# The first dense layer of seven of eight experts as seven chained products of quarter matrices, on one Trainium2 core

## The chip, the cores and the metric

One core of one Trainium2 chip (trn2). The metric is device time in microseconds (us) of the whole program, the median of a few runs. Engines: TensorE (PE; PEld is its weight load), VectorE (DVE), ScalarE (ACT), GpSimd (POOL) and SyncE (SP), which issues the transfers.

## What is computed

Linear attention with exponential features gives 2304 tokens of 512 features (`_attn_ref`, not shown). Then come two layers of eight experts. The change is in the dense one, where every expert sees every token:

```python
N, D, E, F = x.shape[0], 512, 8, 1024
P = sinkhorn(np.exp(logits - logits.max()))
out = np.zeros((N, D), dtype=np.float32)
for e in range(E):
    h = np.maximum(x @ w1[e], 0.0)
    ye = h @ w2[e]
    out += P[:, e:e + 1] * ye
```

`_moe2_ref` then normalises these rows, picks one expert for each row and runs two more layers on the rows of each expert.

## The kernel before, in words

The program has three stages. Attention runs to about 235 us, the dense experts to about 1760 us, the routed experts to the end. Everything is written out engine by engine, each engine's instructions in a fixed order, with waits on semaphores between them. There is no planner. The eight experts are one body for expert 0 and 1, a loop of three turns with two experts each, and one body for 6 and 7 (`experts`).

Numbers are kept as two f16 parts, high and low, and a product takes three matmuls (high x high, high x low, low x high). A block is 384 tokens, six to an expert. `hidden` (L655) makes 128 of the 1024 hidden features for a block: 4 chunks of the 512 inputs x 3 parts = 12 matmuls, the 128x128 weight tile stationary and the 384 tokens moving (L668), into one of four banks of PSUM. `output` (L674) makes 128 tokens of the second layer: 8 chunks x 3 parts = 24 matmuls of 512 columns (L687), the tokens stationary. PE works one block ahead: while it makes the eight hidden pieces of block n+1 it puts the three outputs of block n between them (`dense`, L749).

ACT (`hidden_rows`, L968) reads each hidden piece twice through the relu: as f32 into `tbuf` and as the high f16 part into `hbuf`. DVE (`hidden_lo`, L1265) subtracts to get the low part. `accumulate` (L1301, DVE) adds an output, times the token's weight, to `acc`.

Weights come as f32 (`load_raw`, L362, one buffer `raw`). Each matrix is a job: DVE finds the largest value in four pieces (`largest`, L1142), POOL takes the maximum across partitions, DVE makes a scale (`weight_scale`, L1153), ACT cuts four high parts (`cut_hi`, L926, 1024 elements each) and DVE four low parts (`cut_lo`, L1161). An expert has four jobs: w1 and w2 of the next expert ("A"), and w1 and w2 of the routed layer ("B"), which go through `stage` back to memory for the third stage. The next matrix is loaded only when the last piece of the one before has been cut (`wlo_done`).

At the start PE makes the hidden pieces of block 0, with the gate logits (L791) and the transposed expert embedding (L797, which waits for `emb_norms`, L1256) between them. The first output waits for all four cuts of w2 of expert 0. At the end the rows of `acc` are turned and their logits made (`turn_rows`, `row_logits`); the routing work on them is done for the first 15 rows inside the last block (18 rows of 128 tokens in all) and for the last three behind it.

```python
for c in range(KC):
    for sw, sx in ((0, 0), (0, 1), (1, 0)):
        last = pe.matmul(o, ring[:, slot, sw, FF * c + 128 * j:FF * c + 128 * j + 128],
                         xT[:, sx, c, BLK * blk:BLK * blk + BLK],
                         start=(n == 0), stop=(n == 3 * KC - 1))
```

## Time and profile before

| what | value |
|---|---|
| median of 3 runs | 2067.52 us (2063.56, 2067.52, 2069.84) |
| the profiled execution | its span is 2062.7 us; no time of its own is listed beside it |
| PE busy | 2032.3 us, 99% of the span |
| DVE, ACT, POOL busy | 1008.4, 696.3, 174.8 us |
| L668, first dense layer, 4608 matmuls of 384 columns | 774.4 us busy |
| L687, second dense layer, 3456 matmuls of 512 columns | 769.6 us busy |

The mean duration of a matmul on the page is its latency; matmuls overlap, so what one costs in a row of them is the distance from start to start. The span runs from the first to the last instruction of one execution, and the time of a run is some microseconds more.

### The profile page before, as it was taken

Reading aid. Unit: us, or ns where it says so; the run is one execution under the profiler, and the core shown is the slowest. Engines: PE = TensorE matmul, PEld = TensorE weight load, DVE = VectorE, ACT = ScalarE, POOL = GpSimd, SP = SyncE. Lnnn points to the kernel's source line nnn. Section 1 sums busy time; section 2 is a strip of 40 time slices with the busy share of each in tenths; the row PEclk is TensorE's granted clock in tenths of the full one; section 3 lists DMA queues with packets and bytes.
Section 4 is the critical chain, followed back from the end, with each engine's and each line's share of the span. In section 5 each row is a group of like instructions: output and inputs, shape, how many; then the busy total and the mean of one; then the engine's idle time right before and its main releaser. Section 6 shows DMA issues by size and latency. Waiting matters only on the chain.

```text
span 2062.7 us, 31690 instructions
## 1 busy us (share of the span) xinstructions
PE 2032.3 (99%) x12658; PEld 1206.2 (58%) x12658; DVE 1008.4 (49%) x1606; ACT 696.3 (34%) x1372; POOL 174.8 (8%) x179
## 2 busy tenths in 40 slices
PE   7999999999999999999999999999999999899998
PEld 6888755555555555555555555555555565566775
DVE  6888855544444444444444444444444433644433
ACT  6666533333333333232333333333323332222221
POOL 0753300000000000000000000000000000211110
PEclk9999999999999999999999999999999999899999
DMA  7222111221122112212211221221122240731600
GB/s 215 65 63 65 47 63 61 82 82 41 41 82 82 42 55 99 93 41 82 83 41 42 82 82 42 93 103 51 41 82 82 82 184 21 277 142 45 272 26 8
DMA packets 93247, 169.38 MB, mean 82 GB/s; under 512 B 60454, under 2 KB 60582, under 8 KB 89776
## 3 DMA queue, kind: packets, MB, share of 16 engines
q1 hardware_dynamic: 89104, 157.92, 21.7%
...
## 4 chain that ended last, share of the span: by engine, by line
PE 96%; DVE 1%; DMA 1%; SPq 1%; issue 0%; ACT 0%; POOL 0%; POOLq 0%; DVEq 0%
PE ps L668 36%; PE ps L687 36%; PE ps L869 6%; PE ps L853 4%; PE ps L612 3%; PE ps L627 3%; PE ps L855 2%; PE ps L591 2%; PE ps L600 1%; DMA arena<-in_k_dram 1%; PE ps L576 1%; PE ps L732 1%; PE ps L824 1%; PE ps L702 0%; SPq L360 0%
## 5 line engine op out<-in xcount | busy, mean ns | idle before, releaser
L668 PE MATMUL ps<-arena 128*128 128x384 f16 x4608 | 774.4, 326 | 0.4 <-issue 0.4
L687 PE MATMUL ps<-arena 128*128 128x512 f16 x3456 | 769.6, 379 | 0.0
L668 PEld LDWEIGHTS ps<-arena 128*128 128x128 f16 x4608 | 450.4, 98 | 312.3 <-issue 0.8
L687 PEld LDWEIGHTS ps<-arena 128*128 128x128 f16 x3456 | 338.1, 98 | 391.1 <-DVE arena L1164 0.2
L973 ACT ACTIVATE arena<-ps 128x384 f32<-128x384 f32 x384 | 188.5, 491 | 1019.5 <-PE ps L668 1015.5
L1268 DVE TENSOR_TENSOR arena<-arena 128x384 f16<-128x384 f32 x384 | 214.0, 557 | 312.8 <-ACT arena L977 311.7
L1323 DVE SCALAR_TENSOR_TENSOR arena<-ps,wt,arena 128x512 f32<-128x512 f32 x126 | 94.5, 750 | 435.2 <-PE ps L687 435.0
L977 ACT ACTIVATE arena<-ps 128x384 f16<-128x384 f32 x384 | 186.0, 484 | 0.0
L1148 DVE TENSOR_REDUCE wg<-arena 128x1 f32<-128x1024 f32 x128 | 154.8, 1211 | 28.6 <-DMA arena<-in_moe_w_dram 28.5
L1164 DVE SCALAR_TENSOR_TENSOR arena<-arena,wsc 128x1024 f16<-128x1024 f32 x124 | 158.3, 1277 | 0.8 <-ACT arena L939 0.6
L939 ACT ACTIVATE arena<-arena,wsc 128x1024 f16<-128x1024 f32 x124 | 142.6, 1150 | 1.9 <-DVE wsc L1095 1.9
L853 PE MATMUL ps<-arena 128*128 128x256 f16 x800 | 134.8, 273 | 1.1 <-DVE arena L1559 1.1
L869 PE MATMUL ps<-arena 128*128 x600 | 133.4, 379 | 0.0
L855 PE MATMUL ps<-arena 128*128 128x128 f16 x800 | 133.4, 219 | 0.0
L467 POOL PARTITION_ALL_REDUCE wm<-wg x32 | 12.2, 382 | 1296.2 <-DVE wg L1148 1296.2
L869 PEld LDWEIGHTS ps<-arena 128*128 128x128 f16 x600 | 58.7, 98 | 65.4
L1056 ACT ACTIVATE arena<-ps 128x512 f32<-128x512 f32 x50 | 29.9, 597 | 186.4 <-PE ps L855 186.4
L853 PEld LDWEIGHTS ps<-arena 128*128 x800 | 78.3, 98 | 13.4 <-issue 2.0
L1559 DVE SCALAR_TENSOR_TENSOR arena<-ps,arena 128x512 f32<-128x512 f32 x50 | 34.6, 691 | 98.6 <-ACT arena L1056 98.6
L855 PEld LDWEIGHTS ps<-arena 128*128 x800 | 78.3, 98 | 2.7
L612 PE MATMUL ps<-arena 128*128 128x128 f32 x640 | 74.9, 277 | 0.1
L612 PEld LDWEIGHTS ps<-arena 128*128 128x128 f32 x640 | 73.5, 194 | 0.3 <-ACT arena L904 0.3
...
## 6 DMA issues: line engine op xcount, KB each, us to landing
...
```

The costliest lines, as they stand in the source:

```text
L612: last = pe.matmul(KV_PS[:, 128 * (2 * x + s):128 * (2 * x + s) + 128], kp[:, par, s, MID * x + n, :], vone[:, par, (MID + 1) * x + n, :], ...
L668: last = pe.matmul(o, ring[:, slot, sw, FF * c + 128 * j:FF * c + 128 * j + 128], xT[:, sx, c, BLK * blk:BLK * blk + BLK], start=(n == 0), ...
L687: last = pe.matmul(ps[:, Y_PS + tt, :], hbuf[:, blk % 2, sh, f, 128 * tt:128 * tt + 128], ring[:, slot, 2 + sw, D * f:D * f + D], start=(n ...
L853: pe.matmul(o, w[j, c, 0], x2T[:, u, :, c, :], start=(c == 0), stop=(c == KC - 1), skip_group_check=True)
L855: last = pe.matmul(o[:, 0, :], w[j, c, 1], x2T[:, u, 0, c, :], start=False, stop=(c == KC - 1), skip_group_check=True)
L869: last = pe.matmul(ps[:, 5 + u, :], h2[:, u, sh, f, :], w[f, sw], start=(n == 0), stop=(n == 3 * FC - 1))
L939: act.activation(dst[:, WPC * k:WPC * k + WPC], raw[:, WPC * k:WPC * k + WPC], ACT.Copy, scale=wsc[:, 3:4]).then_inc(whi_done, 1)
L973: act.activation(tbuf[:, j % 2, :], ps[:, j % 4, 0:BLK], ACT.Relu, scale=2.0 ** -HDOWN)
L977: act.activation(hbuf[:, blk % 2, 0, j, :], ps[:, j % 4, 0:BLK], ACT.Relu, scale=2.0 ** -HDOWN)\
L1148: ins = dve.tensor_reduce(wg[:, k:k + 1], raw[:, WPC * k:WPC * k + WPC], AX, ALU.max, apply_absolute_value=True)
L1164: dve.scalar_tensor_tensor(out=d[:, 1, :], in0=raw[:, WPC * k:WPC * k + WPC], scalar=wsc[:, 3:4], in1=d[:, 0, :], op0=ALU.mult, op1=ALU.su ...
L1268: dve.tensor_tensor(hbuf[:, blk % 2, 1, j, :], tbuf[:, j % 2, :], hbuf[:, blk % 2, 0, j, :], ALU.subtract)\
```

## The change

Experts 1 to 7 make the first layer by the Strassen scheme in the variant with fifteen sums. The 512 inputs and the 1024 hidden features are halved, and so are the block's tokens (now 256, nine blocks to an expert): a block's first layer would be eight quarter products of 128 tokens x 256 inputs x 512 features, and seven products of sums and differences of quarters do the same. Each product is 4 groups of 128 features x 2 chunks x 3 parts = 24 matmuls of 128 columns. Three of PSUM's banks 0 to 3 hold a block's products: one bank is a chain on which products 1, 6, 7 and 4 accumulate one after another, one takes 5 and then 3, one takes 2. Between two products of the chain ACT reads the bank into `sums` (`read_part`), and DVE adds other products to it (`join`); relu and cutting follow (`relu_sum`, `joined_lo`, `relu_chain`, `chain_lo`). PE's order in a block is 1, 5, half an output; 2, 6, half; 3, 7, half; 4, half.

The four sums of token quarters are made once, by POOL, ACT and DVE during expert 0, and stored; each block's quarters and sums (3584 columns of f16, 0.9 MB) are then loaded by ACT's queue into one of three buffers, three blocks ahead. The four sums of weight quarters are made by POOL in `raw`, so that w1 is cut in seven pieces instead of four. Expert 0 keeps the plain layer in blocks of 256. Jobs start at given blocks and their maxima, scales and cuts at given steps. `stage` has two small buffers. The routing work behind the dense stage is for the last four rows instead of three, and `row_gates` of the early rows stands behind the last accumulate.

```diff
-BLK = 384
+BLK = 256
...
+        PRODUCTS = {1: ("A11", 0), 5: ("S1", 3), 2: ("A12", 2), 6: ("S2", 5), 3: ("S4", 1), 7: ("S3", 4), 4: ("A22", 6)}
+        ORDER = {0: (1, 5), 1: (2, 6), 2: (3, 7), 3: (4,)}
+        CHAINS = (0, 1, 2), (3, 2, 1)
...
+            def product(e, blk, ub, p, slot, odd):
...
+                if p in (6, 3, 7):
+                    pe.wait_ge(part_read, 3 * n + {6: 1, 3: 2, 7: 3}[p])
+                if p == 4:
+                    pe.wait_ge(c_done, 3 * n + 3)
+                o = {1: chain, 6: chain, 7: chain, 4: chain, 5: crossed, 3: crossed, 2: single}[p]
...
+                for a in range(4):
+                    m = 0
+                    for c in range(2):
+                        for sw, sx in ((0, 0), (0, 1), (1, 0)):
+                            at = x0 + step * sx + 128 * c
+                            last = pe.matmul(o[:, 128 * a:128 * a + 128], wq[slot][:, k, sw, c, 128 * a:128 * a + 128],
+                                             xb[:, blk % 3, at:at + 128], start=(a == 0 and m == 0 and p in (1, 5, 2)), stop=(m == 5),
+                                             skip_group_check=True)
...
+            def read_part(ub, i, p, odd):
...
+                act.wait_ge(prod_done, 7 * n + p)
+                act.wait_ge(hlo_done, STEPS * (ub - 1) + (1, 3, 2)[i])
+                act.activation(sums[:, i, :], ps[:, bank, :], ACT.Copy, scale=2.0 ** -HDX).then_inc(part_read, 1)
...
+            def products_read(ub, blk, k, odd, more):
+                if k == 0:
+                    read_part(ub, 0, 1, odd)
+                    read_part(ub, 1, 2, odd)
+                if k == 1:
+                    relu_sum(ub, 0, 1, 0, 0, odd)
+                    read_part(ub, 2, 4, odd)
+                if k == 2:
+                    relu_sum(ub, 2, 2, 0, 4, odd)
+                    relu_sum(ub, 1, 3, 1, 4, odd)
+                if k == 3:
+                    relu_chain(ub, odd)
...
+            def join(ub, i, p, bank, part):
...
+                dve.wait_ge(prod_done, 7 * n + p)
+                dve.wait_ge(part_read, 3 * n + part)
+                dve.scalar_tensor_tensor(out=sums[:, i, :], in0=ps[:, bank, :], scalar=2.0 ** -HDX, in1=sums[:, i, :],
+                                         op0=ALU.mult, op1=ALU.add).then_inc(c_done, 1)
...
+            def products_joined(ub, k, odd):
+                chain, crossed, single = CHAINS[1 - odd]
+                if k == 1:
+                    join(ub, 0, 3, single, 1)
+                    joined_lo(ub, 0, 1, 0, 0, odd)
+                if k == 2:
+                    join(ub, 2, 5, crossed, 3)
+                    join(ub, 1, 6, chain, 2)
+                if k == 3:
+                    joined_lo(ub, 2, 2, 0, 4, odd)
+                    joined_lo(ub, 1, 3, 1, 4, odd)
```

In `read_part` and `join` the third number counts products in PE's order (1, 5, 2, 6, 3, 7, 4).

The order of PE at the start of the dense stretch. L668 and L803 are the hidden pieces before and now, L791 and L955 the gate logits, L797 and L961 the transposed embedding, L687 and L867 the outputs. Before:

```order
L668 MATMUL ps<-arena 128x384 [waits hhi_done]
L668 MATMUL ps<-arena 128x384 x11
L791 MATMUL ps<-gate_w,arena 128x8 x36
L797 MATMUL ps<-ident,emb_sb 128x8 [waits emb_chain]
L797 MATMUL ps<-ident,emb_sb 128x8 x3
L668 MATMUL ps<-arena 128x384 [waits hhi_done]
L668 MATMUL ps<-arena 128x384 x11
L668 MATMUL ps<-arena 128x384 [waits hhi_done]
L668 MATMUL ps<-arena 128x384 x11
L687 MATMUL ps<-arena 128x512 [waits hlo_done,wlo_done]
L687 MATMUL ps<-arena 128x512 x23
```

Now:

```order
L803 MATMUL ps<-arena 128x2x128 [waits wlo_done,xsplit_done]
L803 MATMUL ps<-arena 128x2x128 x23
L803 MATMUL ps<-arena 128x2x128 [waits den_ready,num_ready]
L803 MATMUL ps<-arena 128x2x128 x71
L955 MATMUL ps<-gate_w,arena 128x8 [waits gate_cut,last_split,xsplit_done]
L955 MATMUL ps<-gate_w,arena 128x8 x215
L961 MATMUL ps<-ident,emb_sb 128x8 [waits emb_chain]
L961 MATMUL ps<-ident,emb_sb 128x8 x3
L803 MATMUL ps<-arena 128x2x128 [waits hhi_done]
L803 MATMUL ps<-arena 128x2x128 x23
L867 MATMUL ps<-arena 128x512 [waits hlo_done,wlo_done]
```

The logits now stand in one row behind the whole first block, the transposition behind them, and 24 matmuls of 256 columns instead of 24 of 384 lie between it and the first output.

The order of DVE behind the embedding's norm at the start. L1268 and L1546 are low halves, L1157 to L1095 and L1426 to L1364 the weight scale, L1164 and L1440 the cuts of w2. Before:

```order
L1157 TENSOR_REDUCE wsc<-wm 128x1 [waits whi_done,wall_done,emb_chain]
L1091 TENSOR_SCALAR winv<-wsc 128x1 [waits wscale_done]
L1093 TENSOR_SCALAR winv<-winv 128x1 [waits wscale_done]
L1095 RECIPROCAL wsc<-winv 128x1 [waits wscale_done]
L1268 TENSOR_TENSOR arena<-arena 128x384 [waits hhi_done,wscale_done]
L1164 SCALAR_TENSOR_TENSOR arena<-arena,wsc 128x1024 [waits whi_done]
L1268 TENSOR_TENSOR arena<-arena 128x384 [waits hhi_done]
L1164 SCALAR_TENSOR_TENSOR arena<-arena,wsc 128x1024 [waits whi_done]
L1268 TENSOR_TENSOR arena<-arena 128x384 [waits hhi_done]
L1164 SCALAR_TENSOR_TENSOR arena<-arena,wsc 128x1024 [waits whi_done]
L1268 TENSOR_TENSOR arena<-arena 128x384 [waits hhi_done]
L1164 SCALAR_TENSOR_TENSOR arena<-arena,wsc 128x1024 [waits whi_done]
```

Now:

```order
L1426 TENSOR_REDUCE wsc<-wm 128x1 [waits whi_done,wall_done,emb_chain]
L1360 TENSOR_SCALAR winv<-wsc 128x1 [waits wscale_done]
L1362 TENSOR_SCALAR winv<-winv 128x1 [waits wscale_done]
L1364 RECIPROCAL wsc<-winv 128x1 [waits wscale_done]
L1546 TENSOR_TENSOR arena<-arena 128x2x256 [waits hhi_done,wscale_done]
L1440 SCALAR_TENSOR_TENSOR arena<-arena,wsc 128x1024 [waits whi_done] x4
L1807 COPY embT<-ps 128x32 [waits embT_done]
L1808 SCALAR_TENSOR_TENSOR ce<-winv,xsc 128x1
L1546 TENSOR_TENSOR arena<-arena 128x2x256 [waits hhi_done]
```

The four cuts stand in one row behind the last low half, instead of one behind each of four.

The order of PE in one block of expert 1, from product 2 to product 4 (all L840), the halves of an output being L867; nothing of the kind stood there before, where every hidden piece waited for `hhi_done` alone:

```order
L840 MATMUL ps<-arena 128x128 [waits c_done]
L840 MATMUL ps<-arena 128x128 x23
L840 MATMUL ps<-arena 128x128 [waits part_read]
L840 MATMUL ps<-arena 128x128 x23
L867 MATMUL ps<-arena 128x512 x12
L840 MATMUL ps<-arena 128x128 [waits part_read]
L840 MATMUL ps<-arena 128x128 x23
L840 MATMUL ps<-arena 128x128 [waits part_read]
L840 MATMUL ps<-arena 128x128 x23
L867 MATMUL ps<-arena 128x512 [waits yacc_done,hlo_done]
L867 MATMUL ps<-arena 128x512 x11
L840 MATMUL ps<-arena 128x128 [waits c_done]
```

The product behind the last half output shown waits for `c_done`, DVE's join. That join on DVE in the same block (L1553 is `join`, L1559 and L1564 low parts, L1623 `accumulate` with L1620 ahead of it, L1440 a cut):

```order
L1440 SCALAR_TENSOR_TENSOR arena<-arena,wsc 128x1024 [waits whi_done] x3
L1553 SCALAR_TENSOR_TENSOR arena<-ps,arena 128x512 [waits part_read,prod_done]
L1559 SCALAR_TENSOR_TENSOR arena<-arena 128x512 [waits hhi_done]
L1620 TENSOR_SCALAR arena<-arena,P 128x512
L1623 SCALAR_TENSOR_TENSOR arena<-ps,wt,arena 128x512 [waits y_done,resc_done]
L1553 SCALAR_TENSOR_TENSOR arena<-ps,arena 128x512 [waits part_read,prod_done] x2
L1559 SCALAR_TENSOR_TENSOR arena<-arena 128x512 [waits hhi_done] x2
L1564 TENSOR_TENSOR arena<-arena 128x512 [waits hhi_done]
```

The two joins of the third step stand behind an `accumulate` and, in this block, behind three cuts earlier in the block.

## Rows read from the trace of the kernel before

**Rows 1.** The page: the span, and the chain that ended last, by engine and line.
```profile
span 2062.7 us, 31690 instructions
...
PE 96%; DVE 1%; DMA 1%; SPq 1%; issue 0%; ACT 0%; POOL 0%; POOLq 0%; DVEq 0%
PE ps L668 36%; PE ps L687 36%; PE ps L869 6%; PE ps L853 4%; PE ps L612 3%; PE ps L627 3%; PE ps L855 2%; PE ps L591 2%; PE ps L600 1%; DMA arena<-in_k_dram 1%; PE ps L576 1%; PE ps L732 1%; PE ps L824 1%; PE ps L702 0%; SPq L360 0%
```

**Rows 2.** Windows, one expert: us, busy (xcount) of each engine, PEclk, DMA share, GB/s.
```profile
639.00:826.00 187.00, 187.00 (x1011) 98.72 (x1009) 80.19 (x118) 58.33 (x112) 1.49 (x4) 1.00 0.18 68
```

**Rows 3.** Timeline, PE, dense stretch: start us, us, engine, line, operation, tiles, shape, xcount.
```profile
1014.01 6.01 PE L668 MATMUL ps<-arena 128*128 128x384 f16 x36
...
1019.86 5.34 PE L687 MATMUL ps<-arena 128*128 128x512 f16 x24
...
1025.04 4.06 PE L668 MATMUL ps<-arena 128*128 128x384 f16 x24
```

**Rows 4.** Timeline, PE and PEld, the later stage; 14 such pairs lie between first and last.
```profile
1854.47 0.27 PE L853 MATMUL ps<-arena 128*128 128x256 f16 x1
...
1854.58 0.22 PE L855 MATMUL ps<-arena 128*128 128x128 f16 x1
1854.58 0.10 PEld L853 LDWEIGHTS ps<-arena 128*128 x1
1854.63 0.27 PE L853 MATMUL ps<-arena 128*128 128x256 f16 x1
...
1856.78 0.27 PE L853 MATMUL ps<-arena 128*128 128x256 f16 x1
```

**Rows 5.** The chain that ended last, in order of time: the gate logits.
```profile
245.43 1.48 PE ps L791 x60
```

**Rows 6.** Timeline, PE and DVE, the start of the dense stretch.
```profile
235.38 10.04 PE L668 MATMUL ps<-arena 128*128 128x384 f16 x60
...
243.25 0.25 DVE L1209 SCALAR_TENSOR_TENSOR gate_w<-gate_raw,gsc,gate_w 128x32 f16<-128x32 f32 x1
...
251.56 0.53 DVE L1262 TENSOR_SCALAR emb_sb<-emb_sb,emb_n 8x512 f32<-8x512 f32 x1
...
259.47 1.28 DVE L1164 SCALAR_TENSOR_TENSOR arena<-arena,wsc 128x1024 f16<-128x1024 f32 x1
...
260.85 5.34 PE L687 MATMUL ps<-arena 128*128 128x512 f16 x24
```

**Rows 7.** Groups by line and shape: line, engine, operation, xcount | busy us, mean ns.
```profile
L985 ACT ACTIVATE arena<-ps 128x512 f32<-128x512 f32 x18 | 10.8, 601 | 7.7 <-PE ps L702 7.7
...
L939 ACT ACTIVATE arena<-arena,wsc 128x1024 f16<-128x1024 f32 x124 | 142.6, 1150 | 1.9 <-DVE wsc L1095 1.9
...
L1323 DVE SCALAR_TENSOR_TENSOR arena<-ps,wt,arena 128x512 f32<-128x512 f32 x126 | 94.5, 750 | 435.2 <-PE ps L687 435.0
...
L1148 DVE TENSOR_REDUCE wg<-arena 128x1 f32<-128x1024 f32 x128 | 154.8, 1211 | 28.6 <-DMA arena<-in_moe_w_dram 28.5
...
L476 POOL TENSOR_TENSOR arena<-arena 128x1024 f16<-128x1024 f32 x4 | 8.5, 2133 | 0.3
```

**Rows 8.** PE's idle time before a row, from the timeline, and the window behind it.
```profile
1774.62 0.66 PE L809 MATMUL ps<-arena 128*128 128x25 bf16 x18 [3.91 <-DVE arena L1507]
...
1775.00:1780.00 5.00, 5.00 (x25) 2.15 (x21) 3.42 (x12) 0.82 (x2) 3.78 (x5) 0.50 0.62 185
```

**Rows 9.** Timeline, SP's queue and DVE: a raw weight load and its first reader.
```profile
1008.32 0.38 SPq L365 DMA_DIRECT2D arena<-in_moe_w_dram  x1
...
1020.51 1.22 DVE L1148 TENSOR_REDUCE wg<-arena 128x1 f32<-128x1024 f32 x1 [2.89 <-DMA arena<-in_moe_w_dram]
```

**Rows 10.** Timeline, DVE, the end: first and last of nine gate operations; a wait.
```profile
1757.46 0.28 DVE L1378 TENSOR_REDUCE rs<-arena 128x15 f32<-128x120 f32 x1
...
1759.35 0.21 DVE L1386 TENSOR_TENSOR entry<-rs,entry 128x15 bf16<-128x15 f32 x1
...
1762.84 0.18 DVE L1340 TENSOR_REDUCE rs<-ps 128x3 f32<-128x24 f32 x1 [1.76 <-PE ps L732]
```

763 lines of the change are left out of this document (503 added, 260 removed).

## The prediction

> **What bounds the kernel now.** The page first: the span is 2062.7 us, and the chain that ended last is TensorE for 96% of it, 36% for the first dense layer (L668), 36% for the second (L687) [rows 1]. Then the table of windows for one whole expert of the middle: 187 us in which PE is busy all 187, DVE 80, ACT 58, at full clock [rows 2]. So in the dense stretch only TensorE's own instructions count, and the other engines have room as long as nothing that PE waits for is late. Third, the order of time on PE: 36 matmuls of 384 columns take 1019.86 - 1014.01 = 5.85 us, so 162.5 ns each; 24 of 512 columns take 1025.04 - 1019.86 = 5.18 us, 215.8 ns each [rows 3]. Per expert 576 x 162.5 + 432 x 215.8 = 93.6 + 93.2 = 186.8 us, which is the measured period: the waits between groups cost nothing.
>
> **The price of a 128-column matmul.** Seven experts now send 128 tokens at a time past each 128x128 weight tile. From the two sizes above a column costs (215.8 - 162.5) / 128 = 0.416 ns, and 2.5 ns come on top of each matmul; so 256 columns should take 109.2 ns and 128 columns 55.8. The later stage has just this pair, with a weight load each: 14 pairs from 1854.47 to 1856.78 take 165.0 ns a pair, and within a pair the 128-column matmul (L855) is followed by the next one after 0.05 to 0.06 us [rows 4]. Each load starts with the matmul before it. The load's own floor shows in the gate logits: 60 matmuls of 8 columns, a fresh 128x128 load for each, take 1.48 us, 24.7 ns apiece [rows 5]. A load therefore fits behind a 128-column matmul twice over. No row has many 128-column f16 matmuls in a run. The bounds are 55.8 ns (load hidden) and 55.8 + 24.7 = 80.5 ns (load in series); I take 55.8, because L855, which has the same size and type and a load before and behind it, runs at it.
>
> The Trainium skill says otherwise ("TensorE: Matmul & The Clock Gate", section "Back-to-back issue gap"): sustained pairs of load and matmul take about 81 ns at 128 columns, against 56 in isolation. By the page an expert's first layer would be 1512 x 81 = 122.5 us, an estimate, and the change a loss; rows 4 contradict it for a single small matmul between two larger ones.
>
> **The sum, against the profiled span of 2062.7 us** (the three runs are 2063.6 to 2069.8, median 2067.5, 4.8 above it; I carry that distance over).
>
> 1. Seven experts. Removed: 576 x 162.5 = 93.6 us. Added: 9 blocks x 7 products x 24 matmuls = 1512 x 55.8 = 84.4 us. Gain 9.2 us each, 64.6 in all. The second layer keeps its 432 matmuls of 512 columns: nothing. An eighth of the work goes, but 2.5 ns for each of 936 more matmuls takes 2.3 us of 11.5 back.
>
> 2. The first expert keeps the plain layer, in blocks of 256: 864 x 109.2 = 94.3 us against 93.6, +0.7.
>
> 3. The start, where cover is lost. Before, PE began at 235.4 and had done 120 matmuls of 384 columns and the gate logits when it reached its first output at 260.85; the last cut of w2, which that output needs, had ended at 260.75: no wait, with 0.1 us to spare [rows 6]. Now PE has 96 matmuls of 109.2 ns (to 245.9) and 216 logits (to 251.2); then it wants the transposed embedding. DVE is free at 243.5 [rows 6] and has, in its queue's order: one low half (512 elements, 0.7, a little under L1323's 0.75 [rows 7]), the four maxima of w2 at 1.2 (to 249.1), the square, two more low halves, the second after ACT's root and relu (to 251.9), the embedding's norm (1.1, to 253.0; before it ended at 252.1 [rows 6]), the weight scale (0.8), a low half, then four cuts of 1.28 [rows 6] behind ACT's first of 1.15 [rows 7]: to about 260.2. So PE idles about 1.8 us, does 0.3 and 2.6 us of work, idles some 4 us more, and starts its first output at 260.2, with 120 x 109.2 = 13.1 us of hidden-layer work done instead of 19.5. Loss (19.5 - 13.1) - (260.85 - 260.2) = 5.8 us.
>
> 4. The clock behind that idle. In the later stage PE idled 3.91 us before 1774.62, and in the 5 us from 1775 the granted clock was 0.50, 1.2 GHz [rows 8]. Bounds: nothing, or some 7 us at half rate, 3.5 us. Nearest row: 5 us at 0.50, so 2.5 us. +2.5.
>
> 5. Between the products nothing, and these are the covers. A product is 24 x 55.8 = 1.34 us, half an output 12 x 215.8 = 2.59; a block is 7 x 1.34 + 4 x 2.59 = 19.7 us. ACT reads a product (0.60) and DVE joins it (0.75) [rows 7]. Product 6 waits for the read of product 1, 5.3 us earlier; ACT has at most two weight cuts (2 x 1.15) ahead of that read. Product 7 waits for the read of 1+6, and that stands on ACT behind the first joined sum, so behind DVE's join of product 2: 0.75 + 0.6 + 0.6 = 2.0 us after product 2, with 5.3 there. The shortest cover is product 4's: it waits for DVE's join of product 6, which may start only when product 7 is done, and between lies one half output, 2.59 us, against 0.75 plus hand-over: 1.6 us to spare. DVE does the accumulate and the other join just ahead of it, both of which can start earlier. DVE's 80 us an expert [rows 2] grow to about 102 (45 for nine blocks of seven operations of about 0.72, less 27 for the 48 low halves, 4 for three more cuts), 11.4 of 19.7 us a block. A gap of 1 us in each of 63 blocks would cost 63 us, so this is where the forecast is soft: lower bound 0, upper bound in my range 20 us (0.3 us a block); I take 0, since PE showed no wait of this kind before [rows 2].
>
> 6. Loads. A raw matrix issued at 1008.32 was read from at 1020.51 [rows 9], 12.2 us. Now a job's last cut falls at about 11.3 us into a block; the next job's maxima begin in the next block at about 11.3 + 12.2 - 19.7 = 3.8 us and last 4 x 1.21; DVE reaches its first join at 8.6 instead of 6.8, ACT has read 1+6 by 10.6, and product 7 comes at 11.9. Covered, by 1.3 us; about 3 us without such a load. The token parts (0.9 MB a block, issued by ACT two blocks ahead) and POOL's weight sums (four of about 2.1 us, its row for 1024 elements [rows 7]) have a block or more of time. With POOL's 24 token sums in the first expert (about 1.6 us each by the same row) nothing is due within 5 us either. 0.
>
> 7. The end. Four rows of tokens instead of three are left over, and the nine small DVE operations of `row_gates` move behind the last accumulate. They took 2.1 us, and in that place DVE waited 1.76 us for PE [rows 10]. 0, bounds -1 and +2.
>
> Sum: -64.6 + 0.7 + 5.8 + 2.5 = -55.6: span 2007.1, time **2012**.
>
> **The rivals.** (a) Some queue is late in some blocks: DVE in blocks with cuts or late loads. For it: 1.3 to 1.6 us of room is little; against it: in the plain blocks nothing but joins stands there. 0.2 to 0.7 us per block gives 13 to 44 us: 2025 to 2056. (b) Slower: the weight load doesn't hide in a run of 128-column matmuls. It decides in `product`'s inner loop: 1512 x 7 x 24.7 ns = 261 us more, so about 2273. The point from which it decides is near: 55.6 us over 10584 matmuls is 5.3 ns, so at 61.1 ns each the gain is gone. Against it rows 4 and 5, for it only that no run of them is in the trace. (c) Slower by the queue: if DVE's join came 2 us later than product 4 in every block, 126 us: 2138; it decides from 0.9 us of idle per block, that is a join 2.5 us later than I have it. Rows 2 and 7 speak against it. (d) The gain doesn't come, because waits just eat it: within 6 us of before.
>
> **Numbers.** A measurement of this kernel tells a change from none at about 0.3%, 6 us. Forecast 0.68 (2003 to 2022), (a) 0.17, (b) 0.05, (c) 0.06, (d) 0.04. The range 2002 to 2040 holds the forecast and most of (a). Faster 0.85, same 0.04, slower 0.11.
>
> **What would show it.** In the changed profile: 24 matmuls of `product` in 1.34 us; an expert's period of 177.6 us; idle on PE of about 2 and 4 us between 250 and 261 and then a stretch at 1.2 GHz; DVE near 100 us busy per expert. The prediction is wrong if PE shows idle before the matmuls of products 6, 7 or 4 in every block, or if a run of products is spaced over 61 ns.

## The result, and the profile after

The changed kernel takes **2043.73 us** (median of four, 2039.45 to 2045.38), the kernel before 2065.88 us in the same comparison: a ratio of 0.9889, 95% interval 0.9873 to 0.9905. It is 1.1% faster, by 22 us. The forecast was 2012 with a range of 2002 to 2040: the sign was right, the gain well under half of what was forecast, and the time lies above the range. The profiled execution took 2045.38 us with a span of 2043.3; the sum had come to a span of 2007.1, so 36.2 us are to be found.

The page of the changed kernel: the span, PE's busy time, the chain that ended last by engine, and PE's two groups of the dense stage. They answer to [rows 1].

```profile
span 2043.3 us, 46309 instructions
...
PE 1981.6 (97%) x19498; PEld 1434.8 (70%) x19498; DVE 1198.9 (59%) x1733; ACT 728.1 (36%) x1214; POOL 298.5 (15%) x261
...
PE 86%; issue 4%; DVE 4%; DMA 3%; POOL 2%; ACT 1%; SPq 1%; POOLq 0%; ACTq 0%; DVEq 0%
...
L867 PE MATMUL ps<-arena 128*128 128x512 f16 x3456 | 799.1, 381 | 24.1 <-DVE arena L1546 24.1
...
L840 PE MATMUL ps<-arena 128*128 128x128 f16 x10584 | 632.6, 219 | 3.9 <-issue 2.5
```

The chain has 10 points less of PE than before; issue, DVE, DMA and POOL have them. L867 (the second dense layer) is the only group of PE with idle time of any size, 24.1 us, all of it ended by DVE's L1546. That is `hidden_lo`, which only expert 0 uses. L840 (the products) idles 3.9 us over 10584 matmuls.

PE's order of time in the middle of a run of products (start, duration, instructions); it answers to [rows 3].

```profile
640.99 2.85 PE L840 MATMUL ps<-arena 128*128 128x128 f16 x48
643.67 2.75 PE L867 MATMUL ps<-arena 128*128 128x512 f16 x12
```

48 matmuls of 128 columns and the next output begin 643.67 - 640.99 = 2.68 us apart: 55.8 ns each, 56.0 as the mean over all 10332 neighbours. The forecast had 55.8. Three of the six periods between the starts of experts are 177.66 us, where the forecast had 177.6; the others are 178.15, 178.34 and 180.37. From expert 7's first product to the end it is 0.7 us more than forecast. So the seven experts do what the sum said. The loss lies elsewhere: the forecast has 166.6 us between the first output and the first product (164.1 of matmuls and 2.5 of slow clock), the trace 195.7. The 36.2 us are thus 29.1 in this stretch, 4.2 in the six periods, 0.7 behind them, and 2.8 by which the first hidden step starts later, less 0.6 between that step and the first output.

PE's order of time from the gate logits to the first product, cut to the rows with a wait and a few neighbours (the bracket is the idle time ahead of the row, and what ended it). It answers to [rows 6].

```profile
255.59 1.76 PE L955 MATMUL ps<-gate_w,arena 128*128 128x8 f16 x60 [2.82 <-issue]
...
257.80 4.73 PE L803 MATMUL ps<-arena 128*128 128x256 f16 x24
262.37 2.75 PE L867 MATMUL ps<-arena 128*128 128x512 f16 x12
...
303.49 2.78 PE L803 MATMUL ps<-arena 128*128 128x256 f16 x24
318.08 5.30 PE L867 MATMUL ps<-arena 128*128 128x512 f16 x12 [11.80 <-DVE arena L1546]
...
344.99 5.30 PE L867 MATMUL ps<-arena 128*128 128x512 f16 x12 [3.36 <-DVE arena L1546]
...
375.15 4.08 PE L867 MATMUL ps<-arena 128*128 128x512 f16 x12 [6.42 <-DVE arena L1546]
...
458.06 2.12 PE L840 MATMUL ps<-arena 128*128 128x128 f16 x35
```

Five waits for L1546 (285.26 with 1.89 us and 418.99 with 0.67 are not shown) add up to 24.1 us. Twelve output matmuls take 5.30 us instead of 2.75 behind two of them (after 11.80 and 3.36 us of idle), and 4.08 behind a third: the granted clock is 0.50, the 1.2 GHz level, from 318.0 to 323.2 and again from 345.0 to 350.0. What is left of the stretch, 195.7 - 164.1 - 24.1 = 7.5 us, is nearly all this clock: 2.55 + 2.55 + 1.33 in these rows, the rest in their neighbours.

What DVE and POOL do around the longest wait (PE stands from 306.3 to 318.08). First POOL, then DVE:

```profile
274.00 6.88 POOL L615 TENSOR_TENSOR arena<-arena 128x768 f32<-128x768 f16 x4 [8.94 <-issue]
280.96 3.70 POOL L621 TENSOR_TENSOR arena<-arena 128x768 f32<-128x768 f32 x2
290.70 0.39 POOL L555 PARTITION_ALL_REDUCE wm<-wg  x1 [6.04 <-issue]
298.35 4.87 POOL L621 TENSOR_TENSOR arena<-arena 128x768 f32<-128x768 f32 x2 [7.26 <-issue]
...
313.15 0.43 POOL L555 PARTITION_ALL_REDUCE sk<-sk  x1 [6.03 <-issue]
```

```profile
291.12 0.16 DVE L1426 TENSOR_REDUCE wsc<-wm 128x1 f32<-128x4 f32 x1 [5.92 <-POOL wm L555]
...
299.26 2.30 DVE L1546 TENSOR_TENSOR arena<-arena 128x512 f16<-128x512 f32 x1
...
305.56 3.84 DVE L1440 SCALAR_TENSOR_TENSOR arena<-arena,wsc 128x1024 f16<-128x1024 f32 x2
309.33 0.68 DVE L1546 TENSOR_TENSOR arena<-arena 128x512 f16<-128x512 f32 x1
313.61 0.17 DVE L1595 TENSOR_SCALAR sk<-sk 128x8 f32<-128x8 f32 x1 [3.61 <-POOL sk L555]
...
317.34 0.68 DVE L1546 TENSOR_TENSOR arena<-arena 128x512 f16<-128x512 f32 x1
```

Two things in these rows are not in the forecast. POOL sits idle about 6 us with the releaser "issue" ahead of each all-reduce that follows a tensor operation, and 7 to 9 us ahead of each tensor operation that follows an all-reduce; DVE stands 5.92 us before `wm` and 3.61 us before `sk`. And L1546, one operation of 128x512, takes 2.30 us at 299.26 and 0.68 at 309.33; L1440 (1.28 us alone) takes 3.84 for two. The fastest, median and slowest of L1546 in expert 0, and of an operation of the same width that reads PSUM:

```profile
L1546 DVE TENSOR_TENSOR arena<-arena x32: 676/691/2839, 263.7 to 456.8; 128x512 f16<-128x512 f32 x32
```

```profile
L1608 DVE TENSOR_SCALAR arena<-ps,ce x15: 742/744/752, 282.4 to 453.9; 128x512 f32<-128x512 f32 x15
```

A third candidate stands on ACT: its cuts of expert 0's second-layer weights wait for the stores of two small buffers, in four waits of 5.0 to 11.2 us (27.7 us). The questions for the runs: is the loss POOL's changes of kind (theory A), ACT's waits for stores (B), or POOL's tensor operations holding DVE's own (C)?

### The profile page after: what moved, and what is told of

Same layout as the page of the kernel before. It is cut to its first block, busy times and chain, and to the rows that moved or that the text cites. A ratio compares the mean times of both kernels' runs of the same rounds, so it can differ in the third digit from the quotient of the medians.

```text
span 2043.3 us, 46309 instructions
## 1 busy us (share of the span) xinstructions
PE 1981.6 (97%) x19498; PEld 1434.8 (70%) x19498; DVE 1198.9 (59%) x1733; ACT 728.1 (36%) x1214; POOL 298.5 (15%) x261
## 4 chain that ended last, share of the span: by engine, by line
PE 86%; issue 4%; DVE 4%; DMA 3%; POOL 2%; ACT 1%; SPq 1%; POOLq 0%; ACTq 0%; DVEq 0%
PE ps L867 33%; PE ps L840 28%; PE ps L1033 6%; PE ps L1017 4%; PE ps L744 3%; PE ps L759 3%; PE ps L1019 2%; PE ps L723 2%; PE ps L803 1%; DMA split_weights<-arena 1%; PE ps L732 1%; POOL arena L615 1%; POOL arena L621 1%; DMA arena<-in_k_dram 1%; DMA arena<-in_moe_w_dram 1%
## 5 line engine op out<-in xcount | busy, mean ns | idle before, releaser
L867 PE MATMUL ps<-arena 128*128 128x512 f16 x3456 | 799.1, 381 | 24.1 <-DVE arena L1546 24.1
L840 PEld LDWEIGHTS ps<-arena 128*128 128x128 f16 x10584 | 612.0, 98 | 64.1 <-issue 3.0
L840 PE MATMUL ps<-arena 128*128 128x128 f16 x10584 | 632.6, 219 | 3.9 <-issue 2.5
L867 PEld LDWEIGHTS ps<-arena 128*128 128x128 f16 x3456 | 329.4, 99 | 370.4 <-DVE arena L1546 25.5
L1170 ACT ACTIVATE arena<-arena 128x512 f16<-128x512 f32 x189 | 119.0, 630 | 510.5 <-DVE arena L1553 510.5
L1440 DVE SCALAR_TENSOR_TENSOR arena<-arena,wsc 128x1024 f16<-128x1024 f32 x145 | 190.7, 1338 | 68.7 <-ACT arena L1097 64.6
L1553 DVE SCALAR_TENSOR_TENSOR arena<-ps,arena 128x512 f32<-128x512 f32 x189 | 130.5, 691 | 159.1 <-PE ps L840 158.6
L1559 DVE SCALAR_TENSOR_TENSOR arena<-arena 128x512 f16<-128x512 f32 x189 | 134.7, 726 | 51.3 <-ACT arena L1170 46.8
L1162 ACT ACTIVATE arena<-ps 128x512 f32<-128x512 f32 x189 | 110.1, 591 | 146.1 <-PE ps L840 146.1
L1623 DVE SCALAR_TENSOR_TENSOR arena<-ps,wt,arena 128x512 f32<-128x512 f32 x126 | 94.4, 750 | 110.0 <-PE ps L867 109.8
L1017 PE MATMUL ps<-arena 128*128 128x256 f16 x800 | 134.8, 273 | 1.3 <-DVE arena L1894 1.1
L1019 PE MATMUL ps<-arena 128*128 128x128 f16 x800 | 133.4, 219 | 0.0
L1564 DVE TENSOR_TENSOR arena<-arena 128x512 f16<-128x512 f32 x63 | 50.7, 804 | 128.0 <-ACT arena L1179 128.0
L1097 ACT ACTIVATE arena<-arena,wsc 128x1024 f16<-128x1024 f32 x64 | 71.6, 1142 | 124.2 <-DMA split_weights<-arena 107.5
L1033 PEld LDWEIGHTS ps<-arena 128*128 128x128 f16 x600 | 58.7, 98 | 65.4
L803 PE MATMUL ps<-arena 128*128 128x256 f16 x864 | 101.9, 276 | 0.0
L803 PEld LDWEIGHTS ps<-arena 128*128 128x128 f16 x864 | 85.7, 99 | 18.3 <-issue 1.1
L1325 ACT ACTIVATE arena<-ps 128x512 f32<-128x512 f32 x50 | 29.8, 597 | 186.4 <-PE ps L1019 186.4
L1894 DVE SCALAR_TENSOR_TENSOR arena<-ps,arena 128x512 f32<-128x512 f32 x50 | 34.6, 691 | 98.6 <-ACT arena L1325 98.6
```

The lines of the kernel that those rows point to most:

```text
L803: last = pe.matmul(o[:, :, a, :], w1_first[:, sw, FF * c + 128 * j:FF * c + 128 * j + 128], xT[:, 2 * blk:2 * blk + 2, sx, c, :], start=(n ...
L840: last = pe.matmul(o[:, 128 * a:128 * a + 128], wq[slot][:, k, sw, c, 128 * a:128 * a + 128], xb[:, blk % 3, at:at + 128], start=(a == 0 a ...
L867: last = pe.matmul(ps[:, Y_PS + tt, :], hbuf[:, odd, sh, tt, f, :], w2[slot][:, sw, D * f:D * f + D], start=(f == 0 and (sh, sw) == (0, 0) ...
L1017: pe.matmul(o, w[j, c, 0], x2T[:, u, :, c, :], start=(c == 0), stop=(c == KC - 1), skip_group_check=True)
L1019: last = pe.matmul(o[:, 0, :], w[j, c, 1], x2T[:, u, 0, c, :], start=False, stop=(c == KC - 1), skip_group_check=True)
L1033: last = pe.matmul(ps[:, 5 + u, :], h2[:, u, sh, f, :], w[f, sw], start=(n == 0), stop=(n == 3 * FC - 1))
```

## The experiments

All were compared with the kernel before on the same chip. Kernels 1, 2, 5, 9, 10 and 13 leave work out or use wrong operands; they are there to tell causes apart, and only the others compute what the reference asks for. The edits are shortened: statements that have lines of their own share one here, `...` stands for what is left out, and remarks behind `#` are added. "Idle" is PE's idle time before output matmuls in expert 0, "stretch" the time from its first output to the first product, both from the profiled execution.

| kernel | us, median | ratio to before, 95% | idle, us | stretch, us |
|---|---|---|---|---|
| changed kernel | 2043.73 | 0.9873 to 0.9905 | 24.1 | 195.7 |
| 1 no token sums | 2020.43 | 0.9764 to 0.9796 | 6.2 | 172.8 |
| 2 no Sinkhorn all-reduces | 2046.13 | 0.9895 to 0.9928 | 28.6 | 197.1 |
| 3 four store buffers | 2040.03 | 0.9862 to 0.9895 | 22.6 | 191.1 |
| 4 logits in bursts | 2042.89 | 0.9878 to 0.9911 | 21.7 | 194.1 |
| 5 small token sums | 2022.33 | 0.9774 to 0.9807 | 6.5 | 173.0 |
| 6 sums on DVE | 2031.80 | 0.9799 to 0.9846 | 13.0 | 184.3 |
| 7 sums on DVE, four buffers | 2019.78 | 0.9763 to 0.9796 | 6.8 | 174.0 |
| 8 as 7, other start | 2019.48 | 0.9754 to 0.9787 | 6.5 | 176.4 |
| 9 no waits for POOL | 2041.29 | 0.9862 to 0.9895 | 22.5 | 194.6 |
| 10 fills for sums | 2023.62 | 0.9776 to 0.9808 | 7.7 | 174.0 |
| 11 as 7, later jobs | 2021.61 | 0.9766 to 0.9798 | 7.3 | 174.7 |
| 12 as 11, other start | 2017.74 | 0.9750 to 0.9783 | 6.8 | 170.2 |
| 13 as 9, four buffers | 2036.06 | 0.9846 to 0.9876 | 18.0 | 186.9 |
| 14 as 12, weight sums later | 2009.39 | 0.9712 to 0.9738 | 1.7 | 163.4 |

(In 12 and 14 one hidden step more, 2.6 us, lies ahead of the first output.)

### 1. No token sums

```diff
-  ... [(q, "xsum", q) for q in range(12)] + ...
-  act.activation(xcut[:, :, X_SUM[i], 0, :], xsum[:, g % 2, i, :, :], ACT.Copy)
+  act.activation(xcut[:, :, X_SUM[i], 0, :], token_piece(g, i), ACT.Copy)
...
+  def token_piece(g, i): return xT...[:, SB * g:SB * g + SB, h, 0, c0:c0 + 256]
```

> Leaves the 24 token sums out (ACT and DVE cut the tokens themselves instead, so four of the seven products get wrong operands); GpSimd is left with its all-reduces and one set of weight sums in expert 0. Theory A (each change of GpSimd between an all-reduce and a tensor operation costs 6 to 9 us, and VectorE waits in its own order behind the late all-reduces): the waits of VectorE for wm and sk in expert 0 go, TensorE's idle time before the output matmuls of expert 0 falls from 24.1 us to under 4, first output to first product falls from 195.7 us to under 170, time 2012 to 2018 us. Theory B (ScalarE waits for the stores of two small buffers, 27.7 us in four waits): these waits stay, TensorE's idle time stays at 10 us or more, time 2026 us or more.

Measured 2020.43 us, 23.3 us less than the changed kernel. The idle time is 6.2 us, between the two expectations, so something other than the sums holds the rest. The windows of both stretches (us; busy time of PE, PEld, DVE, ACT, POOL, with instructions; granted clock, DMA share, GB/s), the changed kernel first:

```profile
262.37:458.06 195.69, 171.55 (x1130) 111.72 (x1128) 116.29 (x176) 61.85 (x95) 62.01 (x40) 0.93 0.28 100
```

```profile
262.24:435.07 172.83, 166.62 (x1129) 110.62 (x1128) 97.08 (x175) 62.19 (x95) 18.47 (x16) 0.99 0.32 114
```

DVE is busy 19.2 us less without the sums, though none of its operations was taken out; about 6.6 of it is that its subtraction now reads f16 tokens (12 operations of 0.55 us in place of 0.95 and more), so not all of the 23.3 us need be the sums'. The clock is 0.99 where it was 0.93.

### 2. No Sinkhorn all-reduces

```diff
-  [(SK0 + 4 * r + 0.5, "sum", r) for r in range(8)] +
-  dve.wait_ge(sk_all, r + 2)
-  ... dve.tensor_scalar(sk[:, 48:56], sk[:, 8:16], 1e-9, None, ALU.add)
+  dve.wait_ge(sk_red, r + 2)
+  ... dve.tensor_scalar(sk[:, 48:56], sk[:, 16:24], 1e-9, None, ALU.add)
```

> Leaves the eight all-reduces of the Sinkhorn rounds out (each partition goes on with its own sum, so the gates are wrong); GpSimd keeps its 24 token sums and the all-reduces of the weight jobs. Theory A: two thirds of the changes of kind go, VectorE's waits for sk (3.6 and 2.2 us) with them, its wait of 5.9 us for wm stays; TensorE's idle time in expert 0 falls to 5 to 14 us, time 2022 to 2034 us. Theory C (tensor operations of GpSimd slow VectorE's own, 0.7 to 2.8 us for the same subtraction): as many tensor operations, so the idle time stays at 18 us or more, time 2038 us or more.

Measured 2046.13 us and 28.6 us idle: theory A falls in this form, theory C's number comes. Without the changes between, POOL's sums run back to back, and DVE is slow over all of them. DVE in the stretch in which PE stands longest (L1439 is 1.28 us alone, L1545 0.69):

```profile
294.05 2.83 DVE L1439 SCALAR_TENSOR_TENSOR arena<-arena,wsc 128x1024 f16<-128x1024 f32 x1
296.80 2.29 DVE L1545 TENSOR_TENSOR arena<-arena 128x512 f16<-128x512 f32 x1
...
302.93 5.22 DVE L1439 SCALAR_TENSOR_TENSOR arena<-arena,wsc 128x1024 f16<-128x1024 f32 x2
```

### 3. Four store buffers

```diff
+  stage_x = view(O_SLOT + SLOT_B + 4 * N * D // 128, 2 * 2 * 1024, f16)...
+  def stage_of(e, g): return (stage, stage_x)[g // 2 if ... e == 0 else 0][:, g % 2]
-  if due(4 * e + 2 * m + g // 2):
-      act.wait_ge(stage_out[g % 2], 16 * (4 * e + 2 * m + g // 2))
+  if isinstance(e, int) and e == 0:
+      if m == 1: act.wait_ge(stage_out[g % 2], 16 * 2)
+  elif due(...): ...
```

> Expert 0's two jobs for the second expert layer get four store buffers where there were two, so ScalarE has no store to wait for within a job; GpSimd's order is as it was. Theory B: ScalarE's waits for split_weights in expert 0 (27.7 us) go and TensorE's idle time falls from 24.1 us to under 8, time 2018 to 2027 us. Theory A: VectorE still stands before wm and sk, and the idle time stays at 15 us or more, time 2034 us or more. A value between says that both are links of one chain.

Measured 2040.03 us, 22.6 us idle. ACT no longer waits for a store of weights in expert 0, and PE idles almost as long: B alone is not the cause. Theory A's number came, as theory C's would have; kernel 2 is against A. DVE's waits for `wm` and `sk` are as long as before (5.9, 4.8, 2.9, 2.8, 5.7 us).

### 4. Gate logits in bursts

```diff
-  hidden(0, STEPS - 1); ... for t in range(NT): (logits of tile t)
+  hidden(0, STEPS - 1, (0,)); gate_logits(0, 5); hidden(0, STEPS - 1, (1,)); gate_logits(5, 10)
+  hidden(1, 0, (0,)); gate_logits(10, 15); hidden(1, 0, (1,)); last = gate_logits(15, NT)
```

> The 216 gate-logit matmuls in three bursts of 60 and one of 36 between halves of hidden steps, and the first hidden step of block 1 ahead of the last burst. If the idle 2.8 us in the row of gate-logit matmuls come from their being many in a row, they go, and the half clock behind them (2.0 us) with them. Theory of the cover: the first output waits for the cut of the second layer's weights, which ends at 262.0 us in the changed kernel and is not touched; TensorE then idles 3 to 5 us before it, and the time stays within 2 us of 2043.7. Rival: the gap was the end of it, the first output comes 4 to 5 us earlier, time 2038 to 2040 us.

Measured 2042.89 us: the theory of the cover holds. The gap in the gate logits shrinks from 2.82 to 0.60 us, and PE then waits 4.16 us for the last cut (DVE L1453) and does its first twelve outputs in 4.16 us. The time is the same in another place.

### 5. Small token sums

```diff
-  pool.tensor_tensor(a[:, i, :, :], x_odd[:, k0:k0 + SB, h, 0, c0:c0 + 256], x_odd[... 1, c0:c0 + 256], ALU.add)
+  pool.tensor_tensor(a[:, i, :, 0:8], x_odd[:, k0:k0 + SB, h, 0, c0:c0 + 8], x_odd[... 1, c0:c0 + 8], ALU.add)
```

> GpSimd issues its 24 token sums in the same places, but each over 3 x 8 columns of 768, and ScalarE and VectorE wait for them as before but cut the tokens themselves (four of the seven products get wrong operands). All changes of GpSimd between an all-reduce and a tensor operation stay, with their 6 to 9 us; its tensor operations no longer last 1.6 to 2.2 us each. Theory A (the changes): VectorE's waits for wm and sk stay at 4 to 6 us, TensorE idles 14 us or more in expert 0, time 2030 to 2044 us. Theory C (the 41 us of GpSimd tensor operations hold VectorE's own up): VectorE's waits for wm and sk shrink, since the requests no longer stand behind 14 us of sums, TensorE idles under 10 us, time 2018 to 2026 us.

Measured 2022.33 us, 6.5 us idle: within 2 us of the kernel without any sums. All changes of kind are still there. POOL, same columns as above:

```profile
272.45 1.24 POOL L619 TENSOR_TENSOR arena<-arena 128x24 f32<-128x24 f16 x4 [9.13 <-issue]
...
280.26 0.39 POOL L559 PARTITION_ALL_REDUCE wm<-wg  x1 [5.95 <-issue]
287.50 1.75 POOL L625 TENSOR_TENSOR arena<-arena 128x24 f32<-128x24 f32 x2 [6.85 <-issue]
```

9.13 us ahead of the first sum, 5.95 ahead of the all-reduce, 6.85 back again, as in the changed kernel; yet DVE waits 1.08 us for that `wm`, not 5.92, because the request no longer stands behind 10.7 us of sums (274.00 to 284.66 in the changed kernel). So the changes of kind by themselves cost next to nothing here. What remained to tell apart is whether the long sums do harm by making all-reduces late (C2) or by slowing DVE (C1).

### 9 and 13. No waits for POOL, with two and four store buffers

```diff
-  across(wm[:, :], wg[:, :], RMAX, wmax_done, todo[m][0] + 1, wall_done)
+  pool.wait_ge(wmax_done, todo[m][0] + 1); pool.sem_inc(wall_done, 1)
...
-  dve.wait_ge(wall_done, n + 1)
-  dve.tensor_reduce(wsc[:, 0:1], wm[:, :], AX, ALU.max)...
+  own = isinstance(n, int) and 2 <= n <= 5                   # expert 0's four jobs
+  if own: dve.wait_ge(wmax_done, n + 1)
+  else: dve.wait_ge(wall_done, n + 1)
+  dve.tensor_reduce(wsc[:, 0:1], (wg if own else wm)[:, :], AX, ALU.max)...
```

(The edit of kernel 2 is in both, that of kernel 3 in 13.)

> The 24 token sums stay on GpSimd at their full size; everything in expert 0 for which VectorE waited on GpSimd is left out (the eight Sinkhorn all-reduces and the four all-reduces of weight maxima; each partition goes on with its own value, so gates and weights are wrong). Theory C1 (GpSimd's tensor operations slow VectorE's own while they run, and that alone makes hidden_lo late): VectorE's subtraction of 128x512 still takes up to 2.3 us, TensorE idles 14 us or more in expert 0, time 2030 us or more. Theory C2 (the all-reduces come late because they stand behind the long sums): TensorE idles under 9 us, as without token sums, time 2018 to 2026 us.

> Token sums at full size on GpSimd; no all-reduce of expert 0 is waited for (left out, as in the run without waits for GpSimd), and four store buffers. If the slow VectorE is enough by itself, TensorE still idles 12 us or more in expert 0 and the time is 2028 us or more. If it needs ScalarE's waits for stores as a second link, idle falls to 4 to 9 us, time 2016 to 2024 us.

Measured 2041.29 us with 22.5 us idle, and 2036.06 us with 18.0. Past the first maximum DVE waits for no all-reduce in expert 0 any more, ACT in 13 for no store of weights, and most of the loss is still there: C1 is enough by itself. PE's two longest waits and the window of the stretch in kernel 9:

```profile
313.18 4.32 PE L867 MATMUL ps<-arena 128*128 128x512 f16 x12 [9.10 <-DVE arena L1550]
...
345.51 5.21 PE L867 MATMUL ps<-arena 128*128 128x512 f16 x12 [9.76 <-DVE arena L1550]
```

```profile
260.89:455.49 194.60, 172.16 (x1129) 112.01 (x1128) 123.10 (x175) 61.98 (x95) 57.88 (x29) 0.93 0.28 101
```

DVE is busy 123.1 us. The same operations take some 102 in kernel 7, with the sums on DVE (124.2 busy, less 22.3 for the 24 sums): POOL's sums lengthen DVE's operations by about 21 us. In the changed kernel they do it by some 12.6 us only (the 19.2 under kernel 1, less 6.6): without all-reduces between them the sums run closer together, so kernels 9 and 13 take one harm away and add to the other. How it looks in a row, DVE in kernel 13, one piece of the queue ahead of PE's wait of 8.25 us at 311.74:

```profile
292.05 1.94 DVE L1580 TENSOR_TENSOR arena<-arena 128x768 f16<-128x768 f32 x1
293.91 2.66 DVE L1452 SCALAR_TENSOR_TENSOR arena<-arena,wsc 128x1024 f16<-128x1024 f32 x1
296.50 2.29 DVE L1558 TENSOR_TENSOR arena<-arena 128x512 f16<-128x512 f32 x1
298.71 2.56 DVE L1580 TENSOR_TENSOR arena<-arena 128x768 f16<-128x768 f32 x1
301.20 5.57 DVE L1452 SCALAR_TENSOR_TENSOR arena<-arena,wsc 128x1024 f16<-128x1024 f32 x2
```

Alone these are 0.95, 1.28, 0.69, 0.95 and 2.48 (for two): 6.35 us of work takes 14.72 us (292.05 to 306.77). No row has a wait; DVE is late because each operation is long.

### 10. Fills for sums

```diff
-  pool.tensor_tensor(a[:, dst, :, :], a[:, p, :, :], a[:, q, :, :], op).then_inc(xs_sum, 1)
+  pool.memset(a.rearrange("p i k n -> p (i k n)")[:, 0:1760], 0.0).then_inc(xs_sum, 1)
```

> In the place of each token sum GpSimd fills 128 x 1760 words with zero (some 1.8 us by the fill of 128 x 512 in 0.52 us), which reads nothing; ScalarE and VectorE wait for them as before but cut the tokens themselves (wrong operands). Theory C2 (lateness): VectorE waits 4 to 6 us for wm and sk as in the changed kernel, TensorE idles 12 us or more, time 2030 us or more. Theory C1 (a slower VectorE): if the fills leave VectorE's own durations alone (0.69 us for 128x512), TensorE idles 6 to 11 us and the time is 2018 to 2028 us; if VectorE is slow beside fills too, this run does not tell the two apart.

Measured 2023.62 us, 7.7 us idle. POOL is busy 56 us in the stretch, nearly the 62 of the changed kernel, and PE hardly notices. POOL and, beside its fills at 282.26, DVE's L1551:

```profile
278.70 0.38 POOL L559 PARTITION_ALL_REDUCE wm<-wg  x1 [5.34 <-DVE wg L1422]
278.94 3.26 POOL L626 MEMSET arena<- 128x1760 f32 x2
282.26 3.19 POOL L621 MEMSET arena<- 128x1760 f32 x2
```

```profile
283.73 0.69 DVE L1551 TENSOR_TENSOR arena<-arena 128x512 f16<-128x512 f32 x1 [2.38 <-ACT arena L1157]
```

The subtraction takes its 0.69 us beside a fill, here and in the eight other rows of its kind. The run says nothing on lateness after all: a fill follows an all-reduce, and an all-reduce a fill, without the idle of 6 to 9 us, so the all-reduces were not late either. So it does not tell C1 from C2; that lateness is not needed rests on 9 and 13 alone.

### 6, 7, 8. Token sums on DVE

```diff
+  SUM_AT = {1: [(0, 0, 4)], 3: [(0, 4, 8)], 6: [(1, 0, 2)], 7: [(1, 2, 5)], 8: [(1, 5, 8)], 9: [(2, 0, 3)], ...}
+  if first and par == 0:
+      for args in SUM_AT.get(sl, ()): x_sums(*args)          # the same 24 operations, as dve.tensor_tensor
```

(Kernel 7 has the edit of kernel 3 besides; kernel 8 has those of 3 and 4, and DVE's work ahead of expert 0 in another order.)

> The same 24 token sums, complete, on VectorE (at some 0.95 us each, by the subtraction of 128x768: 23 us more in its queue, spread over steps 1 to 13 of expert 0), none on GpSimd. If what GpSimd's sums did to VectorE (waits behind them, and a slower VectorE while they run) is the whole loss, TensorE idles 6 to 10 us in expert 0 (6.2 without any token sums) and the time is 2018 to 2026 us. Rival: VectorE's queue is then too full, and hidden_lo comes late in another way: idle 15 us or more, time 2030 us or more.

> The token sums on VectorE and the four store buffers together. If the idle time that was left without token sums (6.2 us) is ScalarE's waiting for stores, it falls to under 4 us and the time to 2014 to 2020 us; if it is VectorE's own queue, the time stays as with the sums on VectorE alone.

> As before, with the gate logits in bursts and VectorE's work before expert 0 in another order (embedding squares ahead of the maxima of the second weight, its scale ahead of the third subtraction), so that the cut which the first output waits for begins some 1.5 us sooner. Expected: first output at 258 to 260.5 us where the changed kernel has it at 262.4, and 1 to 4 us less than with sums on VectorE and four store buffers: 2011 to 2018 us. If the cut begins no sooner, the time stays within 1.5 us of that kernel's.

Measured 2031.80, 2019.78 and 2019.48 us. Kernel 6 has the time of its rival (2030 us or more) and an idle time between the two: DVE does the sums in 0.95 us each (POOL's medians were 1.64 and 1.81), but it now cuts later, and ACT's waits for stores count. With four buffers they go, 12.0 us less, where the same edit gave 3.7 in the changed kernel: B becomes a cost once the larger one is gone. Kernel 7's time came as expected, its idle time (6.8 us in place of under 4) didn't. Nearly all of it is one wait, and DVE's row ahead of it names the cause:

```profile
311.49 4.60 DVE L1400 TENSOR_REDUCE wg<-arena 128x1 f32<-128x1024 f32 x4 [6.53 <-DMA arena<-in_moe_w_dram]
```

```profile
327.62 5.30 PE L847 MATMUL ps<-arena 128*128 128x512 f16 x12 [5.92 <-DVE arena L1529]
```

The second weight matrix of expert 0 comes late: issued at 296.04, it landed after 15.4 us, beside 1.5 MB of token sums that ACT stored from 300.91. Kernel 8 reached its first output 1.0 us sooner after the first hidden step than 7, but idled 1.77 us just ahead of it and did twelve outputs at 1.2 GHz; nothing was won, and its number was missed.

### 11, 12, 14. Later jobs, more cover at the start, weight sums behind an all-reduce

```diff
-  late = isinstance(n, int) and n == 2
+  late = isinstance(n, int) and n in (2, 3, 4)               # 11
...
+  last.then_inc(lg_done, 1); hidden(1, 1)                    # 12: ahead of the first output
...
-  [(STEPS * 4 + 3, "wsum", 2)]
+  [(STEPS * 5 + 0.6, "wsum", 2)]                             # 14
```

(Kernel 11 is 7 with these jobs later and the sums spread more evenly; 12 is 11 with the start of 8 and one hidden step more; 14 is 12 with the one line.)

> Token sums on VectorE, four store buffers, and the second weight job of expert 0 taken one to two steps later (its maxima in steps 9 and 10 in place of 8, its cuts in 12 to 14 in place of 11 to 13; the third job's maxima two steps later too), since VectorE stood 6.5 us before that job's load, which took 15.4 us beside the store of token sums; the sums spread more evenly. If that load is what is left, TensorE idles under 2.5 us in expert 0 and the time is 2009 to 2014 us; if VectorE's queue is too full in any case, the idle time stays at 5 us or more and the time at 2017 us or more.

> The same with the start in another order: gate logits in bursts, embedding squares and second weight scale sooner, and hidden steps 0 and 1 of block 1 ahead of the first output, so that 2.7 us more matmuls cover the cut. Expected: no idle time over 1 us before the first output, no half clock behind it, 3 to 6 us less than the kernel with the later jobs alone: 2005 to 2010 us. If the half clock comes all the same (the bursts are enough to lose it), 0 to 2 us less.

> As the kernel with everything (token sums on VectorE, four store buffers, later jobs, other start), but GpSimd's four weight sums of expert 1 behind the fifth Sinkhorn all-reduce in its order, not ahead of it. If VectorE's wait of 7 us for that all-reduce (behind 11 us of sums and two changes of kind) made the last idle 5.8 us and the half clock behind it, TensorE idles under 2.5 us in expert 0 and the time is 2007 to 2012 us. If ScalarE then waits for the weight sums instead, the idle time moves to the next step and the time stays within 2 us of 2017.7.

Measured 2021.61, 2017.74 and 2009.39 us. The later jobs cut the wait for the load from 5.92 to 1.46 us, but another of 5.86 us took its place, so 11 misses its number. In 12 the start is mended (first output after 0.16 us of idle, at full clock), which gains 3.9 us on 11, as expected, though not the time forecast; the new wait is left: DVE's row, and PE's.

```profile
387.53 0.17 DVE L1613 TENSOR_SCALAR sk<-sk 128x8 f32<-128x8 f32 x1 [6.86 <-POOL sk L560]
```

```profile
389.93 4.38 PE L848 MATMUL ps<-arena 128*128 128x512 f16 x12 [5.75 <-DVE arena L1543]
```

The all-reduce stands on POOL behind four weight sums (11.7 us) and two changes of kind (7.7 and 6.9 us). Here a change of kind does cost. Kernel 14 puts the sums behind it, and the wait is gone:

```profile
259.33 5.35 PE L848 MATMUL ps<-arena 128*128 128x512 f16 x24 [0.16 <-DVE arena L1437]
...
321.11 2.76 PE L848 MATMUL ps<-arena 128*128 128x512 f16 x12 [1.71 <-DVE arena L1543]
```

```profile
259.33:422.70 163.37, 161.66 (x1104) 107.92 (x1105) 121.14 (x201) 60.97 (x93) 19.88 (x16) 1.00 0.34 121
```

```profile
span 2009.3 us, 46292 instructions
...
PE 93%; DVE 3%; DMA 2%; issue 1%; SPq 1%; ACT 1%; POOL 0%; POOLq 0%; DVEq 0%; ACTq 0%
```

Idle in expert 0 is 1.7 us, the clock there 1.00, the chain 93% PE. Kernel 14 computes all that the reference asks for and is faster than both kernels: 2.75% under the kernel before (2.62 to 2.88), 34 us under the changed kernel.

## Why the prediction was wrong, step by step

**Item 1, seven experts: right.** 56.0 ns for 55.8; three periods of 177.66 us for 177.6, the other three together 3.9 us longer, with one idle of 2.54 us ahead of a product at 1014.16 (releaser "issue") and three of 0.3 to 0.5 us behind ACT's read of a product. Rival (b), the weight load that doesn't hide, is refuted over 10584 matmuls, and with it the page's 81 ns (the Trainium skill, "TensorE: Matmul & The Clock Gate", section "Back-to-back issue gap").

**Item 2: right.** Hidden steps and outputs keep 109.2 and 215.8 ns per matmul.

**Items 3 and 4, the start: right in sum, wrong in place.** From the first hidden step to the first output 24.2 us, forecast 24.8. The cut of w2 ended at 262.02 (forecast 260.2). The idle time came as one gap of 2.82 us in the row of 216 gate logits, which I had not foreseen, and the clock behind it cost 4.73 - 2.78 = 1.95 us, forecast 2.5; the first output then waited for nothing. Kernel 4 shows that the cut sets its time either way. The attention stage began its last piece 2.8 us later than in the kernel before; over the fifteen profiled runs of the changed kernel and its variants the first hidden step starts at 234.2 to 235.0 in five and at 236.1 to 238.6 in ten, so most of this can be scatter. Whether the change has a share is not shown: of the kernel before there is one trace.

**Item 5, between the products: right.** L840 idles 3.9 us in all; rival (c), a join late in every block, did not come. Rival (a), a queue late in some blocks, had the right size (2025 to 2056) and named cuts and late loads, but it was priced over 63 blocks of products, and the loss came in expert 0 alone, which has none. That the time lies in it is luck; and the range, said to hold most of (a), holds half of it (up to 2040 of 2025 to 2056). DVE was forecast near 102 us an expert and is 103 to 104 in a period of experts 2 to 6 (114.5 in expert 1's).

**Item 6 failed**, in its last sentence: "With POOL's 24 token sums in the first expert (about 1.6 us each by the same row) nothing is due within 5 us either. 0." The duration was about right (medians of 1.64 and 1.81 us; 44 us busy in all). Two things were missing. I asked only when the sums are due, not what they do while they run: they hold up DVE's operations, and those are due in some 3 us. An output needs the low halves of all four hidden steps of its block. Where nothing disturbs it, the last of them is ready 2.0 us behind its matmuls (434.63 to 436.64), and half an output and one hidden step, 5.2 us, lie between those matmuls and the output that waits. DVE, then PE:

```profile
435.95 0.69 DVE L1546 TENSOR_TENSOR arena<-arena 128x512 f16<-128x512 f32 x1 [2.86 <-ACT arena L1152]
```

```profile
439.84 2.75 PE L867 MATMUL ps<-arena 128*128 128x512 f16 x12
```

And I gave these sums no neighbours in POOL's order, where all-reduces that DVE waits for stand behind them. The term, put at 0, measures 23.3 us by kernel 1 and 21.4 by kernel 5, which both spare DVE 6.6 us besides; moving the sums to DVE gains 20.3 (kernel 7 against 3, four buffers in both). The slower DVE is enough for most of it: with the waits for all-reduces taken out, only 2.4 us are gained (kernel 9). How the loss divides in the changed kernel itself stays open: there POOL's sums lengthen DVE's operations by some 12.6 us, in kernel 9 by 21, and DVE waits 17.5 us for all-reduces, in kernel 1 5.8; no run keeps the lateness and takes the slowness away. That POOL is busy does next to no harm by itself: the same number of fills without reading cost 3.2 us more than no sums at all (kernel 10).

The second part, the 8.7 us above 164.1 that kernel 1 still has in its stretch, is put down to ACT's waits for stores and the late load of the second weight matrix, also of item 6's kind and also set to 0. This is shown in the kernels with the sums on DVE (7, 11, 12 and 14), not in kernel 1 itself. The 12.2 us of [rows 9] became 14.9 in the changed kernel (issued at 317.21, read from at 332.07) and 15.4 in kernel 7, beside the stores of token sums, and expert 0 has no block to spare for them.

The trace of before could not show the hold: its `hidden_lo` takes 541, 558 and 559 ns (fastest, median, slowest of 384), and POOL has no tensor operation beside it. But a rule was there. The Trainium skill, "SBUF — State Buffer", section "SBUF: two separate sides", says that VectorE and GpSimd share a pair of SBUF ports as an exclusive lock: of a VectorE operation with two SBUF inputs and a GpSimd operation that reads SBUF, the one that comes second waits until the first has ended. The runs agree: the subtraction with two SBUF inputs goes from 0.69 to as much as 2.3 us beside a token sum and 2.8 beside a weight sum, the PSUM reader of the same width stays at 742 to 752 ns, and beside fills, which read nothing, the subtraction stays at 0.69. GpSimd's sums lengthen as well, from medians of 1.64 and 1.81 us to 2.34 and 2.66. By that rule the term's upper bound, an estimate from my own price, would have been 24 x 1.6 = 38 us, and a range up to 2050 would have held the result.

**Item 7: right**, 0.7 us.
